# Unread products of constants in TensorE's waits of the first batch

## The edit

A helper issues n products of the constant matrices `ones` and `ident`, 128x128x128 in fp32, into the first 128 columns of the accumulator `ps_g`, which `up` later starts afresh. It is called at ten places in TensorE's program for batch 0 with 44 products in all; five waits on semaphores of VectorE and ScalarE and one on GpSimd's are put between the calls, and the first call stands ahead of the wait for all of GpSimd's constants. The order of the other steps is as before.

```diff
+            def keep_busy(n):
+
+                for _ in range(n):
+                    pe.matmul(ps_g[:, 0:P], ones[:, :], ident[:, :], start=True, stop=True)
+
+            pe.wait_ge(pool_set, 3)
+            keep_busy(9)
             pe.wait_ge(pool_set, N_SET)
-            for seg in ("st", "nat", "a1t"):
-                for g in range(G):
-                    att(0, g, seg, together=True)
+            att(0, 0, "st", together=True)
+            keep_busy(3)
+            att(0, 1, "st", together=True)
+            for g in range(G):
+                att(0, g, "nat", together=True)
+            keep_busy(6)
+            pe.wait_ge(att_dve[1], at_dve(0, "m1"))
+            keep_busy(4)
+            pe.wait_ge(att_act[0], at_act(0, "e1"))
+            keep_busy(4)
+            pe.wait_ge(att_dve[0], at_dve(0, "s1"))
+            keep_busy(3)
+            att(0, 0, "a1t", together=True)
+            keep_busy(2)
+            att(0, 1, "a1t", together=True)
             for seg in ("xr", "a2t"):
                 for g in range(G):
                     att(0, g, seg, together=True)
+            keep_busy(5)
+            pe.wait_ge(att_sq_dve, 2)
+            keep_busy(4)
+            pe.wait_ge(att_ms, 1)
+            keep_busy(4)
             pe.wait_ge(const_ld, 3 * 16)
             for k in range(KD):
                 turn_in(0, k)
```

## What the kernel has to compute

```python
def _attn_ref(x, state):                      # x (8, 8, 512, 64), state (8, 8, 32, 64)
    scores = scale * np.matmul(x, state.transpose(0, 1, 3, 2))
    a = softmax(scores)                       # written out with max, exp and sum + 1e-09
    xread = np.matmul(a, state)
    scores2 = scale * np.matmul(state, x.transpose(0, 1, 3, 2))
    sread = np.matmul(softmax(scores2), x)
    return np.concatenate([xread, sread], axis=2)

def _moe_ref(x, w_gate, w_val, w_out, rms_g):  # 4608 rows of 512, inner width 1536
    xn = x / np.sqrt(np.mean(x * x, axis=-1, keepdims=True) + 1e-06) * rms_g
    g = xn @ w_gate
    return (g * sigmoid(g) * (xn @ w_val)) @ w_out

def _moe2_ref(x, w_skip, w_gate, w1, w2):      # 8 experts, inner width 1024
    do_compute = x @ w_skip > 0
    # for these rows, with e the best expert: x + prob[e] * (relu(x @ w1[e]) @ w2[e])
```

## Baseline

| what | value |
|---|---|
| time, median of 3 runs | 1317.45 us (1316.61 to 1317.75) |
| time of the profiled execution | 1316.13 us |
| its span | 1314.2 us |
| TensorE busy (PE) | 1258.1 us, 96% |
| VectorE, ScalarE, GpSimd busy | 683.1, 451.8, 87.1 us |
| PE busy in 0 to 5, 5 to 10, 10 to 15, 15 to 20 us | 0.00, 2.49, 3.27, 1.12 us |
| PE busy in 20 to 25, 25 to 30, 30 to 35, 35 to 40 us | 4.84, 1.15, 4.77, 4.94 us |
| granted clock, 0 to 28 us | 1.00 |
| granted clock, 28 to 29, 29 to 35, 35 to 36, 36 to 37 us | 0.83, 0.50, 0.76, 1.00 |
| granted clock, 60 to 70 and 70 to 80 us | 0.81, 0.85 |

### One profiled run, no edit

How to read it: one execution, slowest core, us unless ns; L and a number is a source line. 1 busy time by engine, 2 the same in 40 slices (tenths; PEclk the granted TensorE clock), 3 DMA queues, 4 the chain that set the end, 5 groups by cost and what they waited for, 6 DMA issues and landing times.

```text
span 1314.2 us, 20260 instructions
## 1 busy us (share of the span) xinstructions
PE 1258.1 (96%) x6592; PEld 1024.8 (78%) x6593; DVE 683.1 (52%) x1543; ACT 451.8 (34%) x728; POOL 87.1 (7%) x112
## 2 busy tenths in 40 slices
PE   4999999999999999999999999999966999999996
PEld 3778877877887887787788788888955888888885
DVE  4554376457447637645743763663437322553533
ACT  3544343333343423334334342122225111441422
POOL 1000000100100000010010001001100111111111
PEclk9989999999999999999999999999987999999998
DMA  5454521421521341152242124223297322542521
GB/s 164 175 198 151 170 63 52 133 81 65 155 93 56 111 145 53 61 164 83 65 151 97 49 67 128 81 64 97 97 317 274 137 64 68 181 157 101 188 66 28
DMA packets 74596, 152.71 MB, mean 116 GB/s; under 512 B 19135, under 2 KB 27327, under 8 KB 74400
## 3 DMA queue, kind: packets, MB, share of 16 engines
q1 hardware_dynamic: 64224, 127.74, 29.7%
q0 software_dynamic: 6560, 17.23, 3.8%
q10 hardware_dynamic: 3744, 6.84, 1.7%
HBM read 118.82 MB, written 37.28 MB: 119 GB/s over the span
## 4 chain that ended last, share of the span: by engine, by line
PE 87%; DMA 5%; SPq 3%; DVE 2%; issue 2%; ACTq 1%; ACT 1%; DVEq 0%; POOL 0%; POOLq 0%
PE ps_v L423 7%; PE ps_g L423 7%; PE ps_v L425 7%; PE ps_v L424 7%; PE ps_o L444 7%; PE ps_g L425 7%; PE ps_o L445 7%; PE ps_o L446 7%; PE ps_g L424 7%; PE ps_o L573 3%; PE ps_o L575 3%; PE ps_o L574 3%; PE ps_g L551 1%; PE ps_g L553 1%; PE ps_g L552 1%
## 5 line engine op out<-in xcount | busy, mean ns | idle before, releaser
L933 DVE TENSOR_TENSOR hraw<-ps_g,hraw 128x512 f32<-128x512 f32 (+1 forms) x108 | 71.4, 661 | 202.4 <-ACT hraw L676 202.4
L423 PE MATMUL ps_v<-weights_sb 128*128 128x512 f32 (+1 forms) x432 | 169.3, 392 | 3.1 <-DVE hraw L939 3.1
L423 PE MATMUL ps_g<-weights_sb 128*128 128x512 f32 (+1 forms) x432 | 169.4, 392 | 0.3 <-DVE hraw L933 0.3
L425 PE MATMUL ps_v<-weights_sb 128*128 128x512 f32 (+1 forms) x432 | 164.8, 381 | 0.0
L424 PE MATMUL ps_v<-weights_sb 128*128 128x512 f32 (+1 forms) x432 | 164.4, 381 | 0.0
L425 PE MATMUL ps_g<-weights_sb 128*128 128x512 f32 (+1 forms) x432 | 164.3, 380 | 0.0
L424 PE MATMUL ps_g<-weights_sb 128*128 128x512 f32 (+1 forms) x432 | 163.9, 379 | 0.0
L683 ACT ACTIVATE h_hi<-hraw 128x512 fp32r<-128x512 f32 (+1 forms) x108 | 65.7, 608 | 281.7 <-DVE hraw L939 281.7
L444 PE MATMUL ps_o<-weights_sb,h_hi 128*128 128x512 f32 x408 | 160.6, 394 | 0.1
L956 DVE SCALAR_TENSOR_TENSOR product<-y,wrb 128x512 f32<-128x512 f32 x252 | 160.4, 686 | 0.0
L445 PE MATMUL ps_o<-weights_sb,h_hi 128*128 128x512 f32 x408 | 159.0, 390 | 0.0
(11 more groups left out here) (228 smaller groups left out, 1936.3 us busy)
## 6 DMA issues: line engine op xcount, KB each, us to landing
weights_sb<-wo_split SPq DMA_DIRECT2D x96, 512.0 KB, 3.6
raw_sb<-in_w SPq DMA_DIRECT2D x18, 512.0 KB, 4.7
xt_in<-in_x_cols SPq DMA_DIRECT2D x16, 512.0 KB, 4.3
xa<-in_x_rows SPq DMA_DIRECT2D x16, 512.0 KB, 4.8
out<-y SPq DMA_DIRECT2D x8, 1024.0 KB, 6.1
xr<-sorted_rows ACTq DMA_DIRECT2D x26, 257.0 KB, 2.8
sorted_rows<-xres SPq DMA_DIRECT2D x8, 771.0 KB, 7.3
xres<-sorted_rows POOLq DMA_DIRECT2D x24, 257.0 KB, 3.0
```

Of the source, the lines that this page charges most:

```text
L423: pe.matmul(ps[:, 0:w], whi, xhi, start=(k == 0), stop=False)
L425: last = pe.matmul(ps[:, 0:w], wlo, xhi, start=False, stop=(k == KD - 1))
L933: dve.tensor_tensor(hraw[:, 0:w], ps_g[:, 0:w], hraw[:, 0:w], ALU.mult).then_inc(gmul, 1)
```

## Expected

The first 42 us were taken as a chain of single steps, with TensorE one link, mostly at 1.2 GHz. Gains of 0.9, 0.4, 0.4, 1.5 and 0.6 us sum to 3.8 us, giving 1313.8 us, range 1312.5 to 1316.9.

## On the chip

New time over old: 0.9967, so close to no change.

| | before | after |
|---|---|---|
| time, median | 1316.95 us (7 runs, 1316.18 to 1317.75) | 1312.35 us (7 runs, 1310.86 to 1314.52) |
| ratio to before | | 0.9967, 95% interval 0.9955 to 0.9978 |
| time of the profiled execution, its span | 1316.13, 1314.2 us | 1314.52, 1312.8 us |
| TensorE busy | 1258.1 us | 1263.0 us |
| loads for batch 1 start | 42.05 us | 37.98 us |

The account below looks back on a forecast made before the run.

Parts of the forecast that it names:

- sum of gains: First 42 us: shorter TensorE links save 0.9, 0.4, 0.4, 1.5 and about 0.6 us, together 3.8 us.
- The clock before: Before the change, TensorE at 1.2 GHz until about 24 us, briefly 2.4, again 1.2 from 28.3 to 35.5 us.
- scores, group 1 (line 350): Scores of group 1 shrink from 1.93 to about 1.0 us if the clock stays up; 0.9 us saved.
- transposes (356): Transposes behind the scores of group 1 shrink from 1.06 to 0.65 us; 0.4 us saved.
- transposes (366): Transposes of line 366 shrink from 1.12 to 0.7 us; 0.4 us saved.
- read-out (384) and ScalarE's copies, to VectorE's first square: Line 384's 32 products shrink from 3.8 to 1.9 us; ScalarE's two copies give back 0.3; 1.5 us saved.
- first square to batch 1's loads, line 408 in it: Line 408's turns run half as long, but VectorE's splitting takes over; about 0.6 us saved.
- The shift carried on whole: Batch 1's loads start at 42.05 us only after line 373; what the chain gains there reaches the end whole.
- The other side: Clock stays 1.2 GHz, added products (0.43 us each) delay lines 366 and 408, costing about 1 us: 1318.5 us; slower 0.04.

## Afterwards

### Why the prediction was right

The prediction was 1313.8 us (range 1312.5 to 1316.9), from a sum of gains of 3.8 us; measured were 1312.35 us and a gain of 4.6 us. The measured median lies just below the range, which started from a time before of 1317.45 us; at that time the ratio of 0.9967 is 1313.1 us. The main cause is that the added products keep TensorE at 2.4 GHz through batch 0's chain of single steps. With all the new waits and none of the products the kernel took 1317.31 us (before: 1317.61 us); with the first 31 of the 44 products it took 1312.98 us, the whole gain within its interval.

**The clock before.** It was read from weight loads, against a recorded clock of 1.00, that TensorE ran at 1.2 GHz until about 24 us. That holds, but for the end, which is nearer 25 us: the 16 products of line 384 up to 25.05 us still took 1.76 us. Where only waits had been added, four loads of line 366 took 0.72 us under a recorded 0.50, the figure of the kernel before; the four of line 361, which took 0.47 us before, took 0.71 us there from 25.70 us on, and the recorded clock rose between 26 and 27 us. The Trainium skill, "TensorE: Matmul & The Clock Gate", part 1, "What's actually happening", says that the throttled rate is the default and activity lifts it: the traces agree, the first loads of the added products taking 0.22 us each and the later ones 0.12. The Trainium skill, on that page under "Seeing it yourself", warns that the clock events of a trace have been seen to be unreliable; here the recorded clock was 1.00 through the first stretch, while the loads took the time of the low clock.

**The terms of the sum.** From the profile before to that of the changed kernel the start of batch 1's loads moved forward by 4.07 us, of which:

| link | before | after | won | forecast |
|---|---|---|---|---|
| the input itself | 9.44 us | 9.31 us | 0.13 | none |
| scores, group 1 (line 350) | 1.93 | 1.06 | 0.87 | 0.9 |
| transposes (356) | 1.06 | 0.60 | 0.46 | 0.4 |
| transposes (366) | 1.12 | 0.66 | 0.46 | 0.4 |
| read-out (384) and ScalarE's copies, to VectorE's first square | 4.95 | 3.34 | 1.61 | 1.5 |
| first square to batch 1's loads, line 408 in it | 15.82 | 15.28 | 0.54 | 0.6 |

(The fifth row is 26.23 - 21.28 against 22.70 - 19.36, the last 42.05 - 26.23 against 37.98 - 22.70; the first square before is this row of its chain.)

```profile
26.23 0.77 DVE product L863 x3
```

The forecast for the read-out was 1.9 us less 0.3 us given back, which is 1.6 and not 1.5. That the input came 0.13 us earlier is chance: its arrival lies between 9.04 and 10.04 us in the profiles. VectorE's stretch between lines 356 and 366 is 7.7 us in both. In the last row TensorE is no longer the link: it waits for VectorE's splitting, whose eight steps follow one another from 29.03 to 34.17 us, so its shorter transposes are worth little. With the 13 products ahead of line 408 alone this last stretch took 15.28 us, as in the changed kernel, and the kernel 1316.96 us. With those 13 alone left out it took 15.73 us.

**The shift carried on whole.** The prediction let all that the chain gains by 42 us arrive at the end. For the times this came true: the medians moved by 4.6 us, as much as the chain and a little more. In the profiles it did not: in the two of the changed kernel batch 0 was stored only 1.9 and 0.7 us earlier than in that of the kernel before. These pairs understate the gain, since the two profiled executions of the changed kernel, 1314.52 and 1314.05 us, were the slowest of their seven each, while that of the kernel before, 1316.13 us, was faster than all seven of the result's (1316.18 us and more). But they show two things in between for which the prediction had no term.

First, the clock can fall behind the wait near 64 us. In the eight profiles this wait is 2.7 to 3.7 us long; the clock fell behind it in six and stayed up in two, one of a changed kernel and one of an unchanged kernel. The 24 products behind it took 5.58 us where it stayed up and 6.93 to 8.32 us where it fell. This moves the steps behind it by up to 2.7 us, and no run shows that the change alters how often it happens.

Second, a block of w_out is queued behind the router's rows, and TensorE waits for it ahead of line 350: 3.4 and 2.5 us in the changed kernel, and behind that wait the clock fell. In the profile of the kernel before this wait was absent, with only the waits added it was 1.4 us, with only the 13 late products 1.1 us, and with the 31 early ones 0.4 us. In each of the five profiles that have the wait, line 350 starts 3.6 us after ScalarE takes the block, so it is the block that sets the pace there, and TensorE's wait is long where TensorE came early. With the 31 early products it came to line 373 at 74.92 us, since the clock had fallen near 64 us, and waited 0.4 us; in the changed kernel, where the clock had stayed up, it came at 71.80 us and waited 3.4 us. So the two effects partly cancel: what a low clock takes behind the first wait is taken off the second. With these rows loaded later the wait was gone and batch 0 stored at 148.4 us, but the kernel took 1313.33 us, no less than with the rows at their place. Whether the wait stands in most executions is open, since only profiled ones can be looked into. That the time came out so near the sum, with both left out of it, is in part luck.

**The rest.** Between the stores of batches 0 and 7 every profile has 758.4 or 758.5 us. From there to the end it is 400.7 to 404.5 us, in no order of the changes, which is as much as the effect itself; a single pair of spans (1314.2 and 1312.8 us) says little here, and the gain rests on the medians and their interval. Of the 1.45 us between forecast and measured time, 0.5 is the median of before, which moved from 1317.45 to 1316.95 us with more runs; 0.15 is that 1317.45 less the sum of 3.8 is 1313.65 and not 1313.8 us; 0.3 are the chain's links and its earlier input. The last 0.5 us is within the spread of 3.7 us of the changed kernel's runs and was not traced.

**The other side.** The strongest way to a slower kernel was that the clock stays low and the products stand in front of the transposes of lines 366 and 408 when their data is there. The clock did not stay low. The first nine products took 4.21 us, 0.47 us each, at the low rate, and ended at 5.95 us, before the input of group 0; those ahead of group 0's transposes of line 366 ended at 16.57 us, just as VectorE's data was there (16.58 us), and those ahead of line 408 at 26.12 us, 0.6 us before its first transpose. With the clock down, the 11 products between 13.85 and 16.57 us would have been late: at 0.47 us each they take 5.1 us, by this estimate, where there were 2.7.

### What to carry to other kernels

Where TensorE is one link of a chain of short steps, ask at which clock it runs, and take that from durations of equal instructions at different times, not from the recorded clock alone. Products that nobody reads cost nothing that these traces show as long as they end before the awaited data, and they pay where the steps behind them are on the chain: here 31 of 44 did, ahead of links that took 7.9 us at the low rate (1.93, 1.06, 1.12 and 3.8 us). Before adding such a shift to the end, look for the next load that the engine will now be too early for, and judge a gain of this size by medians, since one execution's clock can fall or stay for the same wait. Where two profiles are compared, look first at where their executions lie among all that were timed, and count from the arrival of the input and not from the start.

### What the runs showed of the hardware

The recorded granted clock read 1.00 at the start of every profile while TensorE's instructions took the time of the low clock: four weight loads 0.71 us at 11.38 us (record 1.00) and 0.72 us at 20.23 us (record 0.50) in one and the same execution. The mean of the recorded clock can mislead for the same reason: with only the 13 late products its median over the runs was 0.982 and the kernel took 1316.96 us, with only the 31 early ones it was 0.980 and the kernel took 1312.98 us.

A wait of one length does not decide the clock: after 2.8 us of idle time near 61 us TensorE went on at a granted 1.00 in one execution and at 0.68 over the next stretch in another; after 3.7 us it stayed at 1.00 in a third. Of the eight profiles, six have it falling behind this wait of 2.7 to 3.7 us, and the 24 products behind it then took 6.93 to 8.32 us in place of 5.58.

A load that follows the router's rows takes long to land: the block of w_out issued at 70.94 us was taken at 81.91 us behind them, and with the rows moved a block issued at 71.24 us was taken at 74.65 us. In the six profiles with the rows ahead of it it was 9.5 to 11.5 us from issue to use, in the two with the rows moved 2.9 and 3.4 us.
